# Second expert chosen from the counts of groups 0 to 7 and loaded behind the last y rows; TensorE's key stage as a loop over the batches

## The diff under test

The second expert is chosen on VectorE from the counts of groups 0 to 7, as the largest but for the first; its number is stored, it stands second in the order of experts, and its count is taken as at least one when the table is made. Its weights are loaded as soon as the last output product is done and the last y rows are issued, in place of behind the table and the rows of tile 2. On TensorE the key stage becomes a loop over four batches of five units each, with waits against registers. For that a batch's units take buffers by their number in the batch, the tail unit has buffers of its own (one PSUM bank and two SBUF tensors), keys and queries share one SBUF tensor, in which the first five query units follow the last key units, the last pair of sums moves to another bank with one wait of TensorE on its own product in each tail unit, and the three warming products behind unit 2 fall away.

```diff
         iota_m = sb("iota_m", [P, P])
         full = sb("full", [P, TILES])
         g_over = sb("g_over", [P, TT, TILES])
-        first_e = sb("first_e", [1, 1], I32)
+        first_e = sb("first_e", [1, 2], I32)
+        second = sb("second", [P, E])
+        second_c = sb("second_c", [P, E])
         table = sb("table", [1, TAB], I32)
         table_w = sb("table_w", [1, TAB_W], I32)
         credit = sb("credit", [1, 32])
...
+            def load(U):
+                b, j = batch_at(U)
+                src = kT if U < KUNITS else qT
+                sp.dma_start(kq_sb[:, :, tokens(j)], src[b, :, :, tokens(j)].rearrange("a p s -> p a s")
+                             ).then_inc(kq_in[j], 16)
...
+            for u in range(KUNITS):
+                sp.wait_ge(proj_done, u + 1)
+                load(u + JS)
+                if 2 <= u < ahead + 2:
                     sp.wait_ge(mm_done, u - 1)
                     load_v((u - 2) // JS + 1, (u - 2) % JS)
...
+            sp.wait_ge(second_known, 1)
+            second_no = sp.value_load(first_e[0:1, 1:2], min_val=0, max_val=E - 1)
+            for c in range(CH):
+                load_chunk(second_no, 1, c)
...
-            sp.wait_ge(xg_in, 48)
-            with sp.If(used > 1):
-                with sp.Fori(1, 2) as j:
-                    load_expert(j)
...
+            def choose_second():
+
+
+
+                then(dve.scalar_tensor_tensor(out=second_c[:], in0=keys[:, 1], scalar=float(NT), in1=count[:],
+                                              op0=ALU.mult, op1=ALU.add))
+                then(dve.tensor_reduce(keys[:, 3, 3:4], second_c[:], AX.X, ALU.max))
+                then(dve.tensor_scalar(second_c[:], second_c[:], keys[:, 3, 3:4], None, ALU.is_ge))
+                then(dve.tensor_tensor(second_c[:], second_c[:], rev[:], ALU.mult))
+                then(dve.tensor_reduce(keys[:, 3, 4:5], second_c[:], AX.X, ALU.max))
+                then(dve.tensor_scalar(second[:], rev[:], keys[:, 3, 4:5], None, ALU.is_equal),
+                     dve.tensor_scalar(keys[:, 3, 5:6], keys[:, 3, 4:5], -1.0, float(E), ALU.mult, ALU.add),
+                     dve.tensor_tensor(keys[:, 2], iota_f[:, 0:E], keys[:, 1], ALU.add))
+                dve.tensor_copy(first_e[0:1, 1:2], keys[0:1, 3, 5:6]).then_inc(second_known, 1)
+                then(dve.scalar_tensor_tensor(out=keys[:, 2], in0=second[:], scalar=-float(E), in1=keys[:, 2],
+                                              op0=ALU.mult, op1=ALU.add))
                 then(dve.tensor_tensor(no_later[:], over_tiles(keys[:, 2], E), over_experts(keys[:, 2], E), ALU.is_le),
                      dve.tensor_tensor(earlier[:], over_tiles(keys[:, 2], E), over_experts(keys[:, 2], E), ALU.is_lt))
 
...
+                    if last and c == 8:
+                        choose_second()
...
+            then(dve.tensor_tensor(second_c[:], count[:], second[:], ALU.max))
...
+            def project_ahead(b, j):
+
+
+                to, jj = divmod(j + 2, JS)
+                pe.wait_ge(kq_in[jj], alone(pe, b * 16 + (16 * (to + 1))))
+                pe.wait_ge(dif_ready, alone(pe, b * JS + (j + 1)))
+                acc = jj % 2 * 6
+                if jj < JF:
+                    project_pairs(jj, [bank[acc], bank[acc + 1]])
+                else:
+                    project_pairs(jj, [bank[3][a * TAIL:(a + 1) * TAIL, :] for a in range(2)])
+
...
+            def kv_sum(b, j):
+                pe.wait_ge(exp_done, alone(pe, b * JS + (j + 1)))
+                pe.wait_ge(v_in[j], alone(pe, b * 16 + 16))
                 if j < JF:
                     for a in range(2):
-                        if j == 0 and b:
-                            pe.wait_ge(kv_odd if a else kv_even, 2 * b if a else b)
+                        if j == 0:
+                            if a == 0:
+                                pe.wait_ge(kv_even, alone(pe, b + 1))
...
+                            if i == 7 and a == 1:
+                                mm.then_inc(seventh, 1)
+                                pe.wait_ge(seventh, alone(pe, b + 1))
...
-            for U in range(KUNITS):
+            for U in range(2):
                 project(U)
-                if U < 3:
-                    keep_warm(3, 3)
-                if U >= 2:
-                    kv_sum(U - 2)
+                keep_warm(3, 3)
+            with pe.Fori(0, B) as b:
+                for j in range(JS):
+                    project_ahead(b, j)
+                    kv_sum(b, j)
```

More of the change, by code:

```diff
@@ L129, in build @@
         a_ctx = ExitStack()
-        k_sb = sb("k_sb", [P, NPAIR, S], F32, a_ctx)
+        dif_tail = sb("dif_tail", [P, NPAIR * F], F32, a_ctx)
+        feat_tail = sb("feat_tail", [P, 2, NPAIR * P], F32, a_ctx)
         phi = sb("phi", [P, F], F32, a_ctx)
-        q_sb = sb("q_sb", [P, NPAIR, S], F32, a_ctx)
+        kq_sb = sb("kq_sb", [P, NPAIR, S], F32, a_ctx)
         kv_sb = sb("kv_sb", [P, B, 2, 2 * NPAIR, V1], F32, a_ctx)
@@ L186, in build @@
         wlg_in = sem("wlg_in")
-        k_in, v_in, q_in = ([sem(f"{x}_in{j}") for j in range(JS)] for x in "kvq")
+        kq_in, v_in = ([sem(f"{x}_in{j}") for j in range(JS)] for x in ("kq", "v"))
         proj_done = sem("proj_done")
@@ L195, in build @@
         qt_done = sem("qt_done")
+        seventh = sem("seventh")
         den_done = sem("den_done")
@@ L223, in build @@
         early_ready = sem("early_ready")
+        second_known = sem("second_known")
         early_at_ready = sem("early_at_ready")
@@ L262, in over_tiles, with batch_at, own_tail, slot @@
             return x.rearrange("p (o e) -> p o e", o=1).to_broadcast([P, n, E])
-        def unit_at(U):
-            b, j = divmod(U % KUNITS, JS)
-            return k_sb if U < KUNITS else q_sb, b, j
+        def batch_at(U):
+            return divmod(U % KUNITS, JS)
+        def own_tail(U):
+            return U < KUNITS and U % JS == JF
+        def slot(U):
+            return U % JS % 2 if U < KUNITS else U % 2
         def heads(j):
@@ L301, in load_v @@
                 sp.dma_start(v_sb[:, JF, 0:NPAIR // 2, 0:D, :], v_tail[b]).then_inc(v_in[JF], 16)
-            load_k(0, 0)
+            load(0)
             for a in range(2):
@@ L306, in _ @@
             for j in range(1, JS):
-                load_k(0, j)
+                load(j)
                 load_v(0, j - 1)
@@ L310, in _ @@
             ahead = KUNITS - JS
[L311 to L315, removed]
+            for u in range(KUNITS):
+                sp.wait_ge(proj_done, u + 1)
+                load(u + JS)
+                if 2 <= u < ahead + 2:
                     sp.wait_ge(mm_done, u - 1)
                     load_v((u - 2) // JS + 1, (u - 2) % JS)
-            for j in range(JS):
-                load_q(0, j)
             sp.dma_start(w_lg[:, :, 0:E], w_router).then_inc(wlg_in, 16)
@@ L337, in _ @@
                     sp.wait_ge(proj_done, KUNITS + u + 1)
-                    load_q(u // JS + 1, u % JS)
+                    load(KUNITS + u + JS)
                 if u >= 3:
@@ L369, in load_chunk @@
             def load_chunk(e, j, c):
-                if c >= HALF or not isinstance(j, int):
+                if not isinstance(j, int):
                     sp.wait_ge(e_raw[c % HALF], alone(sp, j * 32 + 16 * (c // HALF)))
+                elif j or c >= HALF:
+                    sp.wait_ge(e_raw[c % HALF], j * 32 + 16 * (c // HALF))
                 sp.dma_start(e_w[:, bass.ds((j % 2) * CH * CW + c * CW, CW)],
@@ L407, in _ @@
             for i, (s, n) in enumerate(((tr_free, 2), (prod_ready, 2), (hi_ready, 2), (lo_ready, 2), (y_copied, 2), (lg_done, 1),
-                         (l2_done, 1), (o_ready, 1),
+                         (l2_done, 1), (o_ready, 1), (kv_even, 1), (kv_odd, 2),
                          *((s, 16) for s in y_out))):
@@ L533, in kv_copy @@
                 act.wait_ge(mm_done, (b + 1) * JS)
-                act.activation(kv_sb[:, b, :, 7, :], bank2[1].rearrange("f (a d) -> f a d", a=2)[:, :, 0:V1], ACT.Copy
+                act.activation(kv_sb[:, b, :, 7, :], bank[2][:, 0:2 * V1].rearrange("f (a d) -> f a d", a=2), ACT.Copy
                                ).then_inc(kv_odd, 1)
@@ L542, in features, with by_half @@
                 for sign in range(2):
-                    ins = act.activation(dst(feat[:, U % 2, sign]), dst(src), ACT.Exp, scale=1.0 - 2 * sign)
+                    ins = act.activation(dst[sign], src, ACT.Exp, scale=1.0 - 2 * sign)
                 ins.then_inc(exp_done, 1)
[L546 to L550, removed]
+            def by_half(U, x):
+                return x.rearrange("f (c t) -> f c t", c=2)[:, :, 0:heads(U % JS) * TAIL]
             for U in range(KUNITS):
                 act.wait_ge(dif_ready, U + 1)
-                features(U, dif[:, U % 2], by_token(U))
+                if own_tail(U):
+                    features(U, dif_tail[:], [feat_tail[:, sign] for sign in range(2)])
+                else:
```

(87 more changed lines are left out.)

## The program it belongs to

```python
# linear attention: batch 4, heads 8, seq 576, head_dim 64, 128 features
def phi(x):
    proj = einsum('bhsd,df->bhsf', x, w_phi)
    proj = proj - max(abs(proj), axis=-1)
    return concatenate([exp(proj), exp(-proj)])
q_p, k_p = phi(q), phi(k)
kv = einsum('bhsf,bhsd->bhfd', k_p, v); z = sum(k_p, axis=2)
x = (q_p @ kv) / (q_p . z + 1e-6)             # -> 2304 tokens x 512
# gated MLP, hidden 1536
x = (silu(x @ w_gate) * (x @ w_val)) @ w_out
# 8 experts, each token goes to one of them
e = argmax(x @ moe2_w_gate, axis=1)           # weights [512, 8]
gate = softmax(x @ moe2_w_gate)[e]; eom = sigmoid(x @ w_output_gate)[e]
out = gate * eom * (relu(x @ w1[e]) @ w2[e])  # w1 [8,512,1024], w2 [8,1024,512]
```

## Where the time went without the edit

| what | value |
|---|---|
| time, median of 3 runs | 914.1 us |
| profiled execution | 914.23 us, its span 912.5 us |
| TensorE (PE) busy | 883.0 us, 97% of the span |
| VectorE, ScalarE, GpSimd busy | 371.7, 266.5, 163.8 us |
| PE in the chain that ended last | 92% of the span |
| PE busy in 12 to 66 us (key stage) | 51.62 of 54.00 us |
| PE busy in 66 to 120 us (end of the keys, queries) | 49.70 of 54.00 us |
| PE busy in 175 to 700 us | 518.00 of 525.00 us |
| granted TensorE clock, mean of the span | 0.991 |
| granted clock in 676 to 678, 678 to 684, 684 to 690 us | 0.94, 0.50, 0.95 |
| DMA busy share in 672 to 680, 680 to 682, 682 to 684 us | 0.98 to 1.00, 0.95, 0.58 |
| value sums of one key unit (timeline, at 31.32 us) | 64 products in 2.18 us |
| span after the last matmul | 12.5 us |

### Profiler output for the unedited kernel

The page is one execution under the profiler, slowest core; times in us unless marked ns, Lnnn a source line. Parts: engine busy times, 40 slices in busy tenths (PEclk is TensorE's granted clock), DMA queues, the critical chain, the costliest instruction groups (busy, mean ns, idle before and its releaser), DMA issues.

```text
span 912.5 us, 21552 instructions
## 1 busy us (share of the span) xinstructions
PE 883.0 (97%) x8176; PEld 795.6 (87%) x8177; DVE 371.7 (41%) x827; ACT 266.5 (29%) x488; POOL 163.8 (18%) x222
## 2 busy tenths in 40 slices
PE   8998999999999999999999999999979999999994
PEld 6897998989999898999989999898858888888883
DVE  5776885313223142232313223145754323624431
ACT  4564444222122121212221222125233122413311
POOL 5874302500000000000000000000123232423322
PEclk9999999999999999999999999999989999999997
DMA  9885733200000100001000010005061114215100
GB/s 265 243 228 162 237 112 119 86 24 24 13 34 0 45 1 11 34 0 46 0 18 28 9 37 0 23 1 203 29 220 49 44 46 159 105 39 212 43 33 18
DMA packets 52898, 68.50 MB, mean 75 GB/s; under 512 B 11886, under 2 KB 37614, under 8 KB 52848
## 3 DMA queue, kind: packets, MB, share of 16 engines
q1 hardware_dynamic: 46000, 45.20, 15.4%
q0 software_dynamic: 6560, 22.56, 7.9%
q10 hardware_dynamic: 288, 0.02, 0.0%
HBM read 54.11 MB, written 14.70 MB: 75 GB/s over the span
## 4 chain that ended last, share of the span: by engine, by line
PE 92%; DMA 3%; issue 2%; DVE 1%; SPq 1%; POOLq 0%; POOL 0%; ACT 0%; ACTq 0%; DVEq 0%
PE bank L1174 34%; PE bank L1195 15%; PE bank L1287 11%; PE bank L1315 11%; PE bank L1066 4%; PE bank L1143 4%; PE bank L1090 4%; PE bank L1302 2%; PE bank L1211 2%; PE bank L1126 1%; PE bank L1238 1%; PE bank L1204 1%; DMA e_w<-w 1%; DMA xg<-y_rows,early_rows 1%; PE bank L1164 1%
## 5 line engine op out<-in xcount | busy, mean ns | idle before, releaser
L849 DVE TENSOR_TENSOR prod<-silu,bank 128x256 f32<-128x256 f32 x108 | 45.5, 421 | 236.7 <-ACT silu L576 236.4
L1174 PE MATMUL bank<-x_hi,wg_hi 128*128 128x256 f32 x432 | 125.3, 290 | 0.0
L1174 PE MATMUL bank<-x_hi,wv_hi 128*128 128x256 f32 x432 | 122.3, 283 | 0.0
L1174 PE MATMUL bank<-x_lo,wv_hi 128*128 128x256 f32 x432 | 122.3, 283 | 0.0
L1174 PE MATMUL bank<-x_hi,wv_lo 128*128 128x256 f32 x432 | 122.2, 283 | 0.0
L1174 PE MATMUL bank<-x_hi,wg_lo 128*128 128x256 f32 x432 | 122.1, 283 | 0.0
L1174 PE MATMUL bank<-x_lo,wg_hi 128*128 128x256 f32 x432 | 122.1, 283 | 0.0
L576 ACT ACTIVATE silu<-bank 128x256 f32<-128x256 f32 x108 | 41.5, 384 | 253.0 <-PE bank L1174 253.0
L1195 PE MATMUL bank<-wo_hi,h_hi 128*128 128x512 f32 x216 | 86.7, 401 | 0.0
L1195 PE MATMUL bank<-wo_hi,h_lo 128*128 128x512 f32 x216 | 84.5, 391 | 0.0
L1195 PE MATMUL bank<-wo_lo,h_hi 128*128 128x512 f32 x216 | 84.3, 390 | 0.0
(11 more groups left out here) (199 smaller groups left out, 1608.0 us busy)
## 6 DMA issues: line engine op xcount, KB each, us to landing
e_w<-w SPq DMA_DIRECT2D x32, 512.0 KB, 5.8
stage<-w_out POOLq DMA_DIRECT2D x16, 384.0 KB, 4.0
x_in<-x_rows SPq DMA_DIRECT2D x9, 512.0 KB, 3.6
y_rows<-y_sb SPq DMA_DIRECT2D x18, 256.0 KB, 2.0
k_sb<-kT SPq DMA_DIRECT2D x16, 256.0 KB, 4.6
v_sb<-v SPq DMA_DIRECT2D x16, 256.0 KB, 4.7
q_sb<-qT SPq DMA_DIRECT2D x16, 256.0 KB, 3.8
x_rows<-x_sb SPq DMA_DIRECT2D x16, 256.0 KB, 3.7
```

Of the source, the lines that this page charges most:

```text
L849: dve.tensor_tensor(prod[:, c % 2, :], silu[:, c % 2, :], bank[2 + c % 2][:, 0:GT], ALU.mult).then_inc(prod_ready, 1)
L1174: mm = pe.matmul(acc[:, 0:GT], w[:, k, cols], x[:, k, :], start=(k == 0 and i == 0), stop=(k == KC - 1 and i == 2))
```

## Expected

TensorE, busy 97% of the span, was taken to bound the kernel, so only its waits or slow-clock work could be won. The sum was 914.1 - 6.8 (second expert) - 0.2 (key stage) = 907.1 us, range 903.0 to 912.5.

## On the chip

About level: a run takes 0.45% less time than it did.

| | before | after |
|---|---|---|
| time, median of 20 runs | 913.42 us | 909.25 us |
| range of the runs | 910.09 to 917.76 us | 907.55 to 913.81 us |
| ratio of after to before | | 0.9955, 95% interval 0.9945 to 0.9966 |
| profiled execution, its span | 914.23 us, 912.5 us | 908.68 us, 906.9 us |
| last product begins, to the end of the span | 899.45 us, 13.0 us | 893.87 us, 13.0 us |

The kernel is 0.45% faster, 4.1 us by the ratio. The two profiled executions lie 5.6 us apart, which is more than the medians, so the traces tell where time goes and the repeated runs how much.

What follows compares the result with a forecast made beforehand.

Steps and rivals of the forecast that it cites:

- the class that had been given 0.23: Whole kernel: time within 0.5% of before, chance 0.23, beside 0.70 for faster by over 0.5% and 0.07 for slower.
- the 6.0 us wait of TensorE for h_sb: Second expert, tile 2: TensorE's one long wait, 6.0 us, claimed to go once the weights are issued at about 644.
- the start of ScalarE's four copies: Second expert, ScalarE's split: copies begin at about 669.6 and end near 674, when TensorE needs h_sb.
- the slow stretch: TensorE at half clock behind the idle time, 680.9 to about 684.6: claimed to go, worth some 1.8 us.
- the gather of tile 1: Under the new weight load it takes 7.5 us, landing near 651.2: about 1.0 us of new waiting.
- choosing the expert on VectorE: Second expert: the steps that choose it run in VectorE's idle time.
- the key stage: TensorE's key stage as a loop: net about 0, between -4 and +8 us; entered in the sum as -0.2.
- The price of the loop: Key stage: three jumps back, about 80 register waits and four waits of TensorE on its own product, 3 to 4 us.
- the case for a slower kernel: Key stage: register waits unhidden, 0.6 us a unit, 20 units cost 12 us; time about 916 us; slower given 0.07.
- The stalls for instructions that could go: Key stage on TensorE: issue stalls of 2.1 and 1.2 us may shrink with shorter code.
- The three warming products: Key stage on TensorE: three warming products go, a gain of some 0.7 us.
- the expert stage: Second expert: the h_sb wait and half-clock stretch go, less new waiting for the gather; net -6.8 us.

## Afterwards

### Why the prediction was right in direction and too large in size

The measured outcome is 4.1 us faster (0.9955, from 0.9945 to 0.9966), at 909.25 us. Its main cause is that the second expert's weights are issued at 644 in place of 670 us: ScalarE no longer stands in its split waiting for them, and TensorE's wait for h_sb, the output of the expert's first layer, fell from 6.0 to 1.0 us. With this part alone the kernel took 907.84 us, 5.5 us less than before by the ratio; with the loop alone it took 915.2 us, 1.3 us more, and kept a wait of 5.6 us. The forecast was 907.1 us with a range of 903.0 to 912.5, so the time lies in the range; of the 7.0 us forecast, 4.1 came. A gain of over 0.5% had been given a chance of 0.70; the gain is 0.45%, in the class that had been given 0.23.

- That the 6.0 us wait of TensorE for h_sb would go entirely was too much; 1.0 us was left. The step that failed is the start of ScalarE's four copies, set at 669.6 us. They began at 671.96: ScalarE was free at 669.94 and the table complete at 670.19, but 2.02 us of issue time passed behind its last instruction, in which ScalarE reads two numbers of the table, decides a branch and enters a loop. With these written out the copies began at 670.29 and the wait was gone, though the time was 908.62 us, no different from the kernel after.
- Behind it a wait of 0.5 us for hT_lo, the low part of the transposed h_sb, came up that the forecast did not have. VectorE's share of the split takes 4.63 us, and the scaling of the tile before stands in front of hT_lo. With both engines' splits begun 1.7 to 1.9 us earlier this wait was 1.2 us, since the scaling then waited 1.14 us for its gathered factors, so a second limit lies just behind the first.
- That the slow stretch would go with the idle time was right. Before, the granted clock was 0.50 (1.2 GHz) in 678 to 684 us, after TensorE had idled from 674.9 on; after, it is 1.00 there, as in all three other kernels with the early load, while the kernel with the loop alone fell to 0.50 again. It was put at 1.8 us and is worth about 1.4: from the transposes of h_sb to the first product of layer 2 it took 3.93 us before, and after 3.00 us, of which 0.51 are the wait for hT_lo. The Trainium skill, on the page "TensorE: Matmul & The Clock Gate", Part 1, describes a monitor that sets the array's clock by how busy the array is; the fall behind the idle time and its absence after agree with it.
- That the new load would hold up the gather of tile 1 by 1.0 us did not happen. The gather was issued at 643.60, 0.85 us ahead of the load, and landed in 4.1 us (3.3 before), not in the 7.5 us of a gather under a running load; its rows were needed 7.2 us after its issue.
- That choosing the expert on VectorE would cost nothing was right: no wait of TensorE for prod, VectorE's product in the MLP, appears in the trace after.
- That the key stage would come out at about 0 was wrong by some 1.3 us by the runs of the loop alone (from nothing to 2.7), and by 0.73 us between the two traces, at the start of the query stage. All three of its terms were off, in part against each other.
  - The price of the loop was put at 3 to 4 us, an estimate that rested on no row. By the starts of the instructions it is about 5: the stall in the first pass costs 1.4 us more than before, each return 0.6 to 0.7 us (0.47 to 0.59 us of it idle), and TensorE's wait on its own product 0.4 us in each of the four batches. The waits on registers, feared at 0.6 us a unit in the case for a slower kernel, show no gap between units.
  - The stalls for instructions that could go were put at 3.3 us. Three later ones went (0.37, 1.21 and 1.76 us of idle time), worth 4.0 us by the starts.
  - The three warming products, put at 0.7 us, gave 0.1. They took 0.75 us, but the first sum behind them begins at 11.94 us with them and at 11.84 without: TensorE waited 1.08 us in place of 0.46 for the keys just ahead, and in the kernel with the stage written out, where the keys came sooner, it waited 0.43 us for the exponentials instead.
  - With the same stage written out on TensorE the kernel took 907.5 us, 1.7 us less than with the loop by the ratios, though the intervals (0.9920 to 0.9952 and 0.9945 to 0.9966) overlap; in the traces it is 2.1 us.

In sum: the expert stage was put at -6.8 us and gave -5.5, the key stage at -0.2 and gave +1.3. The first miss is the 1.5 us of waits that stayed or came up and 0.4 us of the slow stretch, less the 1.0 us of the gather that never came; the rest is within what the runs resolve, as the interval of this part alone is 3.7 to 7.2 us. The second is the loop. That the gather cost nothing hid half of the first miss, which was luck, not a step of the forecast.

The stalls in the key stage and the returns of the loop have different causes. The stalls in straight code and in the first pass, 13 in this kernel and the five beside it, end 1.3 to 1.7 us after a packet of the instruction queue has landed, and the one in the first pass, 2.06 us, follows a packet that landed at 17.98 us, against 17.22 before with 0.79 us of stall. This fits a TensorE that waits for the instructions in the packet; no run moved a packet by itself, and why it came later with the loop was not tested. The returns are another matter: between 28 and 80 us the kernel with the loop has no such packet (10 before), and each return idles 0.47 to 0.59 us all the same. On this, the page "Runtime: NRT & Kernel Launch" of the Trainium skill, section "Instruction fetch mechanics", states that instructions are fetched ahead in sequence in blocks of 16 KiB and that a taken branch out of the present window stalls for a fetch. The block size agrees with this profile (0.62 MB in 38 packets, 0.46 MB in 28); the returns here cost their half microsecond without one. Whether it goes to the jump or to the register waits behind it was not tested.

### What to carry to other kernels

When a wait is traced to a late transfer, an earlier transfer buys only the distance to the next thing in that engine's line: look up how long the engine takes from its last input to its first instruction, branches and table reads included, and which other engine stands right behind. Count the slow clock after a long idle time as part of the wait's price. A loop in place of straight code on an engine that is always busy can pay at every return, so take the two halves of such a change apart: here one half gave 5.5 us and the other took 1.3 back. Filler work that falls away is a gain only if nothing else was late at that place. Price a stall by the starts of the instructions around it, not by its idle time alone: 1.21 us of idle time cost 1.42.

### What the runs showed of the hardware that was not expected

Reading two numbers of a table, one branch and the entry of a loop took ScalarE 2.02, 2.06 and 2.14 us in three kernels ahead of the first copy, against 0.33 us with only the wait. The return of TensorE's loop in the key stage cost 0.6 to 0.7 us with no instruction packet in flight, while the return of its loop over the MLP groups shows no idle time at all. There the products start about 0.12 us apart, in the key stage 0.034 us; that this is the reason was not tested. A tail with a wait of TensorE on its own product took 0.38 us longer than one without, of which the profile shows 0.15 to 0.17 as idle. Stalls for instructions in unrolled code differed from kernel to kernel: 4.1 us in four pieces in the key stage before, 4.7 us in four with the second expert alone, 1.3 us in two with the new stage written out. All ten of them end 1.3 to 1.7 us after a packet of the instruction queue has landed.
